# All sums of the gate's blocks in the second layer's last stage: on GpSimd instead of VectorE

## What was changed

The four sums of every batch are issued by GpSimd, in the order of the batches, each as soon as its loads have landed. VectorE no longer makes any of them; it keeps the sums of the weights, which use the same helper. One wait is added ahead of the first `empty_out`, on VectorE's own gates. The sizes, the order of the loads and all other work stay.

```diff
@@ -1236,11 +1236,6 @@
                 to_hi, to_lo = a_slot(p)
                 dve.tensor_tensor(to_lo, w_late[p % 2], to_hi.bitcast(F32), ALU.subtract).then_inc(wo_split, 1)
 
-            def make_gs(b):
-
-                dve.wait_ge(g_in[g_slot(b)], 64 * g_fills(b))
-                four_sums(g_raw[g_slot(b)], gs_made, 4 * b)
-
             def rest_of_g2(b):
 
                 dve.wait_ge(g2_hi_made, b + 1)
@@ -1263,6 +1258,7 @@
                 if t >= 2:
                     dve.wait_ge(out_done[t % 2], 32 * (t // 2))
                 elif t == 0:
+                    dve.wait_ge(gate_s, GROUPS)
                     dve.wait_ge(gs_out[0], 16 * GROUPS // 2)
                 dve.tensor_tensor(e[:, 0:5:4, :], s1_sb[:, None, :].broadcast_to([P, 2, HALF]), y26,
                                   ALU.add).then_inc(e_made, 1)
@@ -1306,8 +1302,6 @@
                 make_c22(n)
                 if spread:
                     gate_of_s(n - 1)
-                if GROUPS - 5 < n < GROUPS - 2:
-                    make_gs(n - (GROUPS - 4))
                 if p == FPAIRS - 2 and U + 1 < TWINS:
                     rest_of_xx(U + 1, "T1")
 
@@ -1319,19 +1313,14 @@
                 make_c22(GROUPS - 1)
                 rest_of_g2(1)
                 make_c12(GROUPS - 1)
-                make_gs(2)
                 rest_of_w_out(FPAIRS - 2)
                 rest_of_g2(2)
-                make_gs(3)
                 rest_of_w_out(FPAIRS - 1)
                 rest_of_g2(3)
-                make_gs(4)
                 gate_of_p(GROUPS - 1)
                 rest_of_g2(4)
-                make_gs(5)
                 gate_of_s(GROUPS - 2)
                 rest_of_g2(5)
-                make_gs(6)
                 gate_of_s(GROUPS - 1)
 
             def tile(T, first=False, last=False):
@@ -1415,8 +1404,6 @@
                 group(n)
             last_group()
             for b in range(6, BATCHES):
-                if b + 1 < BATCHES:
-                    make_gs(b + 1)
                 rest_of_g2(b)
                 if b % 4 == 2:
                     empty_out(b // 4 - 1)
@@ -1425,10 +1412,27 @@
 
         @block.gpsimd
         def _(pool):
+            def four_sums(at, made, done):
+
+                a21, a11, a12, a22, s1, s2, s4 = (at[:, HALF * i:HALF * i + HALF] for i in range(OPS))
+                pool.tensor_tensor(s1, a21, a22, ALU.add).then_inc(made, 1)
+                pool.tensor_tensor(a21, a11, a21, ALU.subtract).then_inc(made, 1)
+                pool.wait_ge(made, done + 1)
+                pool.tensor_tensor(s2, s1, a11, ALU.subtract).then_inc(made, 1)
+                pool.wait_ge(made, done + 3)
+                pool.tensor_tensor(s4, a12, s2, ALU.subtract).then_inc(made, 1)
+
+            def make_gs(b):
+
+                pool.wait_ge(g_in[g_slot(b)], 64 * g_fills(b))
+                four_sums(g_raw[g_slot(b)], gs_made, 4 * b)
+
             pool.memset(ident[:, :], 0.0).then_inc(ident_zero, 1)
             pool.wait_ge(ident_zero, 1)
             pool.affine_select(out=ident[:, :], in_=ident[:, :], compare_op=ALU.not_equal, fill=1.0, base=0,
                                pattern=[[-1, P]], channel_multiplier=1).then_inc(identity, 1)
+            for b in range(BATCHES):
+                make_gs(b)
 
 
 def kernel(q, k, v, moe_w_in, moe_w_out, moe2_w_in, moe2_w_out):
```

## The computation

```python
def reference(**kwargs):
    attn_out = _attn_ref(q, k, v)                 # (4, 8, 576, 64), softmax in chunks of 64
    x = attn_out.transpose(0, 2, 1, 3).reshape(2304, 512)
    x = _moe_ref(x, moe_w_in, moe_w_out)          # h = x @ w_in; g = h * tanh(softplus(h)); g @ w_out
    return _moe2_ref(x, moe2_w_in, moe2_w_out)

def _moe2_ref(x, w_in, w_out):
    h = x @ w_in                                  # 2304 x 2048
    g = np.where(h >= 1, h, np.where(h <= -1, 0.0, (h + 1) ** 2 / 4))
    return g @ w_out                              # 2304 x 512
```

## Where the time went without the edit

| | |
|---|---|
| median of the runs | 815.2 us (813.63 to 815.9) |
| profiled execution, its own time | 816.48 us |
| span of its trace | 814.7 us |
| TensorE matmul busy | 796.4 us, 98% of the span |
| VectorE busy | 552.0 us, 68% |
| ScalarE busy | 318.8 us, 39% |
| GpSimd busy | 0.7 us, 6 instructions |
| mean granted clock of TensorE | 0.994 |

### Profiler output for the unedited kernel

How to read it: one execution, slowest core, us unless ns; L and a number is a source line. 1 busy time by engine, 2 the same in 40 slices (tenths; PEclk the granted TensorE clock), 3 DMA queues, 4 the chain that set the end, 5 groups by cost and what they waited for, 6 DMA issues and landing times.

```text
span 814.7 us, 14605 instructions
## 1 busy us (share of the span) xinstructions
PE 796.4 (98%) x6094; PEld 786.6 (97%) x6094; DVE 552.0 (68%) x931; ACT 318.8 (39%) x402; POOL 0.7 (0%) x6
## 2 busy tenths in 40 slices
PE   7899999999999999999999999999899999999998
PEld 7899999999999999999999999999899999999998
DVE  6788557746665763664555668778587898777773
ACT  4544332312333221331334446447577543333331
POOL 0000000000000000000000000000000000000000
PEclk8999999999999999999999999999999999999999
DMA  6643253333325343344132252342766555444421
GB/s 220 192 150 113 65 179 127 136 110 111 136 84 190 116 137 110 110 151 186 49 132 91 97 188 103 140 171 98 264 238 208 169 175 156 130 130 130 130 79 52
DMA packets 74370, 113.16 MB, mean 139 GB/s; under 512 B 6208, under 2 KB 47168, under 8 KB 74304
## 3 DMA queue, kind: packets, MB, share of 16 engines
q1 hardware_dynamic: 73872, 111.44, 40.5%
q10 hardware_dynamic: 432, 0.79, 0.3%
HBM read 69.21 MB, written 42.99 MB: 138 GB/s over the span
## 4 chain that ended last, share of the span: by engine, by line
PE 86%; DVE 7%; DMA 3%; ACT 2%; issue 1%; SPq 0%; ACTq 0%; DVEq 0%
PE ps L597 8%; PE ps L598 7%; PE ps L599 7%; PE ps L578 7%; PE ps L580 7%; PE ps L579 7%; PE ps L631 7%; PE ps L633 7%; PE ps L634 7%; PE ps L718 6%; PE ps L720 6%; PE ps L719 6%; DMA raw<-k_blocks 1%; PE ps L539 1%; PE ps L507 1%
## 5 line engine op out<-in xcount | busy, mean ns | idle before, releaser
L857 ACT ACTIVATE raw<-ps 128x384 f32<-128x384 f32 x96 | 47.2, 492 | 261.0 <-PE ps L580 250.4
L597 PE MATMUL ps<-xg_hi,w_hi 128*128 128x384 f32 x384 | 130.2, 339 | 3.5 <-DVE xg_lo L1139 3.5
L598 PE MATMUL ps<-xg_lo,w_hi 128*128 128x384 f32 x384 | 128.3, 334 | 0.0
L599 PE MATMUL ps<-xg_hi,w_lo 128*128 128x384 f32 x384 | 128.3, 334 | 0.0
L578 PE MATMUL ps<-xg_hi,w_hi 128*128 128x384 f32 x380 | 127.0, 334 | 0.1
L580 PE MATMUL ps<-xg_hi,w_lo 128*128 128x384 f32 x380 | 127.0, 334 | 0.0
L579 PE MATMUL ps<-xg_lo,w_hi 128*128 128x384 f32 x380 | 126.9, 334 | 0.0
L718 PE MATMUL ps<-w_hi,xg_hi 128*128 128x256 f32 x334 | 94.8, 284 | 1.2 <-DVE xg_lo L1254 1.0
L719 PE MATMUL ps<-w_lo,xg_hi 128*128 128x256 f32 x334 | 94.5, 283 | 0.0
L720 PE MATMUL ps<-w_hi,xg_lo 128*128 128x256 f32 x334 | 94.5, 283 | 0.0
L1121 DVE CAST xg_hi<-raw 128x384 fp32r<-128x384 f32 x96 | 34.2, 357 | 76.9 <-PE ps L599 76.8
(11 more groups left out here) (107 smaller groups left out, 1497.1 us busy)
## 6 DMA issues: line engine op xcount, KB each, us to landing
g_scratch<-raw SPq DMA_DIRECT2D x48, 384.0 KB, 2.3
raw<-g_scratch SPq DMA_DIRECT2D x144, 128.0 KB, 2.5
sums<-raw SPq DMA_DIRECT2D x16, 896.0 KB, 5.1
raw<-sums SPq DMA_DIRECT2D x16, 896.0 KB, 4.8
raw<-w_in SPq DMA_DIRECT2D x24, 256.0 KB, 2.9
raw<-w_out SPq DMA_DIRECT2D x24, 256.0 KB, 3.7
raw<-q_blocks SPq DMA_DIRECT2D x18, 256.0 KB, 4.8
raw<-v_blocks SPq DMA_DIRECT2D x18, 256.0 KB, 3.0
```

The source lines that it names most:

```text
L597: pe.matmul(bank, wh, gh, start=(s == 0), stop=False)
L598: pe.matmul(bank, wh, gl, start=False, stop=False)
L599: mm = pe.matmul(bank, wl, gh, start=False, stop=(s == CHUNKS - 1))
```

## A guess before measuring

TensorE was taken to bound the stage, VectorE second. At most 1.0 us of waits returning, against slower sums at the start, summed to -1.0 to +1.5 us, likeliest no change: 815.4 us, range 813.0 to 828.0.

## On the chip

Change in run time: +0.37%.

The changed kernel takes 818.85 us (median of 20 runs, 817.09 to 821.62). The kernel before, run again beside it, takes 816.02 us (20 runs, 813.63 to 817.95). The ratio is 1.0037 with a 95% interval of 1.0028 to 1.0047: slower by 0.37%, some 3 us. The profiled execution took 819.07 us; its span is 817.3 us.

The account below looks back on a forecast made before the run.

Parts of the forecast that it names:

- a cost spread over the whole stage: Last stage: GpSimd at 5.4 us a batch, 0.4 us over TensorE's pace in some 30 batches, giving 827 us.
- the forecast's own sum: Whole kernel: -1.0 to +1.5 us, likeliest about no change, 815.4 us.
- TensorE bounds the stage: Last stage, 700 to 740 us: TensorE busy 40.00 of 40 us, a batch of 42 matmuls taking about 5.0 us.
- the 1.0 us of its two waits on VectorE: After 560 us: all TensorE loses to VectorE, so at most 1.0 us, 0.1% of the time, can come back.
- about what the relief gives: Start of the stage, where VectorE's lead is short: slower GpSimd sums may cost about what relieving VectorE gives; no separate figure.
- 2.6 to 4.9 us a batch: GpSimd's four sums with one hand-over of 0.23 us: under TensorE's 5.0 us, so expected to stay hidden.
- the strongest way to a slower kernel: GpSimd cannot read during VectorE's low parts: 4.6 to 6.9 us a batch, 827 us at 5.4; slower 0.36, shared with dearer operation.

## Afterwards

### Why the forecast of no change missed a small loss

The main cause of the 0.37% is that GpSimd makes the sums of two of the 36 batches, 2 and 3 (counted from 0), too late. Its operation is held up while VectorE makes a low part, a subtraction of two SBUF operands, and at the start of the last stage four of the eight operations of these batches meet such a subtraction. The sums then took 6.35 and 6.41 us, where VectorE took 1.54 us for batch 2. TensorE had less than 1 us to spare there: counted from the same instruction of the stage before, the low parts of batch 2 were ready 2.2 us later than they had been, and TensorE waited 1.4 us for them. For both batches it waited 2.9 to 3.2 us in all three traces of the changed kernel, where the kernel before waited 1.0 us in all, at later batches. With the sums of these two batches back on VectorE the kernel took 816.33 us, which can't be told from the 816.14 us of the kernel before beside it; with these two alone on GpSimd it took 820.4 us.

The forecast was about no change, 815.4 us in a range of 813.0 to 828.0, with a chance of 0.57 for a time within 0.3% of the kernel before and 0.36 for a slower one. The 818.85 us lie in the range, and by 0.37% (interval 0.28 to 0.47%) just on the slower side of that line. That the range held them is in part luck: its upper end was set for a cost spread over the whole stage, which did not come, and the forecast's own sum, +1.5 us at most, fell short of the 2.8 us between the medians.

- The forecast held that TensorE bounds the stage and that at most the 1.0 us of its two waits on VectorE could come back. The first was right: from 660 us on TensorE ran 336 matmuls in 40 us, and the two waits of 0.5 us were gone. The second was a little low: with fills in place of the sums, where these waits go and no others come, the stage took 192.0 us instead of 193.5 (in the traces, from the start of the last low part of a weight block ahead of it to the start of the last matmul), so the two waits had cost 1.5 us. VectorE was freed of 42 us of work (552.0 to 510.0 us busy), and little more than these 1.5 us could show.
- The forecast priced GpSimd's operation at 0.58 to 1.16 us, from 0.29 us for half the columns with one input. Alone it took 0.74 us, and four of them follow each other in about 2.9 us. This was right.
- The forecast put the slower sums at the start of the stage at "about what the relief gives", and its sum at +1.5 us at most, with no row for that figure. This is the step that failed, a term of the sum that was mis-sized: it reckoned with 2.6 to 4.9 us a batch, and blocking made them 6.4 us. The net was 1.9 to 2.2 us by the waits alone in the traces, and 3 us (2.3 to 3.8 us by the interval) in the runs.
- The forecast named the blocking as the strongest way to a slower kernel, but gave it the price of the whole stage, 827 us. The mechanism is there, its price was wrong. Behind the start, GpSimd meets one low part a batch, so that three operations last 0.74 us and one about 2.4; they overlap a little, and a batch takes 4.6 us, under the 5.0 us that TensorE needs. GpSimd was busy 98% of the time from 660 to 740 us without holding up anything. What it cost lay only where a load had just landed and TensorE was close behind.
- That the blocking is by GpSimd's reads was shown by fills in place of the sums. They write the same columns and read nothing: no operation beside a low part was stretched, the waits went, and the kernel took 814.14 us, 0.22% below the kernel before. By this run the change would have been a small gain without the blocking. The Trainium skill (SBUF — State Buffer, Who interferes with whom) says that a VectorE instruction with two SBUF inputs contends with a GpSimd instruction that reads SBUF and not with one that only writes it. These runs agree: beside low parts sums took 2.35 to 2.52 us against 0.74 us alone, and fills 0.31 us throughout.
- Open: in one trace of three the granted clock fell to 0.50, the level of 1.2 GHz, for between 3 and 4 us after the second wait, which cost about 1.5 us more. The stage took 3.5 us more than before in that trace and 1.8 us more in the two others. How often the clock falls in the runs, and so how the 3 us of the median divide between waits and clock, isn't settled.

### What to carry to other kernels

Before moving elementwise work to GpSimd, lay its operations beside VectorE's operations with two SBUF inputs, and price a batch as nearly the sum of both, not as the longer: here 2.9 us of sums became 4.6 us in the steady stage, with one subtraction of 2.02 us, and 6.4 us at the start, where two subtractions fell on one batch. Work taken off an engine that does not bound the stage brings little by itself (42 us of VectorE's time were worth some 1.5 us), so look first for the place where the lead is shortest, and leave there the engine that answers fastest.

### What the runs showed of the hardware

- GpSimd and VectorE exclude each other for whole operations when GpSimd reads SBUF and VectorE has two inputs from SBUF. A GpSimd operation of 0.74 us that met a low part of 2.02 us lasted up to 2.6 us and ended about 0.6 us after the low part; a low part that met GpSimd lasted up to 2.6 us too. VectorE's `scalar_tensor_tensor` with two SBUF inputs was held up too (mean 1488 ns instead of 951), while its operations with one input in PSUM kept their time (0.56 us for 384 columns, 0.68 us for 512).
- One kind of VectorE operation with a single SBUF input met GpSimd as well: a `TENSOR_SCALAR` on 128 x 768 fp32, SBUF to SBUF, 0.56 us alone, lasted 0.73 to 1.14 us where it met the sums of the first two batches, and 0.79 us where it met their fills, one of which lasted 0.61 us instead of 0.31. So the fills are harmless beside the low parts, not beside everything (VectorE and GpSimd in the kernel with fills):

```profile
584.98 0.79 DVE L1223 TENSOR_SCALAR raw<-raw 128x768 f32<-128x768 f32 x1
585.41 0.61 POOL L1423 MEMSET raw<- 128x256 f32 x1
```

- The same 128 x 256 fp32 operation with two inputs lasts 0.74 us on GpSimd and 0.42 us on VectorE; a fill of that size lasts 0.31 us on GpSimd.
- Idle time of TensorE cost more than its length: two waits of 0.45 and 0.54 us put the matmuls behind them 0.71 and 0.80 us late.
- Two idle spans of TensorE of 1.42 and 1.77 us, with 5.3 us of work between them, were followed in one trace by a granted clock of 0.50, the level of 1.2 GHz, for between 3 and 4 us. Spans of 1.21 and 1.77 us, as far apart, in another trace of the same kernel were not, nor were spans of 1.06 and 2.38 us in the kernel with two batches on GpSimd.
